# Row transposes spread among the input transposes of a chunked gated scan

**Profile.** The page is one execution under the profiler, slowest core; times in us unless marked ns, Lnnn a source line. Parts: engine busy times, 40 slices in busy tenths (PEclk is TensorE's granted clock), DMA queues, the critical chain, the costliest instruction groups (busy, mean ns, idle before and its releaser), DMA issues.

```text
span 1353.0 us, 28082 instructions
## 1 busy us (share of the span) xinstructions
PE 1246.9 (92%) x9337; PEld 1166.9 (86%) x9339; DVE 796.0 (59%) x2113; ACT 736.5 (54%) x1305; POOL 374.0 (28%) x521
## 2 busy tenths in 40 slices
PE   4777679967999999999999998999999999999997
PEld 4766558744999999999999996999999999999996
DVE  4888877777566566656666666443355535335332
ACT  6999646552667666766666665443344434334332
POOL 0000000002444354445444432222222222222222
PEclk7999876668999999999999999999999999999999
DMA  6778423202122222223132211722133313111111
GB/s 233 252 292 280 174 90 94 94 2 79 56 79 71 73 78 73 76 74 99 52 105 75 79 40 55 211 76 74 46 101 99 107 47 107 47 43 41 43 39 46
DMA packets 58398, 128.59 MB, mean 95 GB/s; under 512 B 7766, under 2 KB 33631, under 8 KB 58304
## 3 DMA queue, kind: packets, MB, share of 16 engines
q1 hardware_dynamic: 39088, 74.08, 16.1%
q0 software_dynamic: 18224, 53.02, 12.4%
q10 hardware_dynamic: 992, 0.28, 0.1%
HBM read 94.09 MB, written 35.10 MB: 95 GB/s over the span
## 4 chain that ended last, share of the span: by engine, by line
PE 82%; DVE 9%; issue 3%; ACT 3%; DMA 1%; DVEq 0%; POOL 0%; POOLq 0%; ACTq 0%; SPq 0%
PE ps L1038 12%; PE ps L1042 12%; PE ps L1039 12%; PE ps L1077 12%; PE ps L1062 6%; PE ps L1063 6%; PE ps L1061 6%; PE ps L1076 5%; PE ps L1024 3%; PE ps L931 3%; PE ps L866 2%; DVE arena L1393 2%; PE ps L918 2%; DVE arena L1226 1%; PE ps L850 1%
## 5 line engine op out<-in xcount | busy, mean ns | idle before, releaser
L1038 PE MATMUL ps<-xTh,w1h 128*128 128x256 f32 x1312 | 376.0, 287 | 4.3 <-issue 2.7
L1042 PE MATMUL ps<-xTl,w1h 128*128 128x256 f32 x1312 | 372.6, 284 | 0.2 <-DVE xTl L1613 0.2
L1039 PE MATMUL ps<-xTh,w1l 128*128 128x256 f32 x1312 | 372.2, 284 | 0.0
L1728 DVE SCALAR_TENSOR_TENSOR hidl<-ps,hidh 128x512 fp32r<-128x512 f32 x328 | 225.8, 691 | 226.4 <-ACT hidh L724 225.1
L724 ACT ACTIVATE hidh<-ps 128x512 fp32r<-128x512 f32 x328 | 195.1, 596 | 246.1 <-PE ps L1042 246.1
L1038 PEld LDWEIGHTS ps<-xTh,w1h 128*128 128x128 f32 x1312 | 252.0, 192 | 5.4 <-issue 3.1
L1039 PEld LDWEIGHTS ps<-xTh,w1l 128*128 128x128 f32 x1312 | 252.5, 192 | 1.7
L1042 PEld LDWEIGHTS ps<-xTl,w1h 128*128 128x128 f32 x1312 | 252.5, 192 | 0.4 <-DVE xTl L1613 0.4
L1077 PE MATMUL ps<-w2hl,hidh 128*128 128x512 f32 x672 | 239.0, 399 | 0.1
L1061 PE MATMUL ps<-w2hl,hidh 128*128 128x264 f32 x640 | 184.6, 288 | 0.0
L1062 PE MATMUL ps<-w2hl,hidh 128*128 128x264 f32 x640 | 182.6, 285 | 0.0
(11 more groups left out here) (313 smaller groups left out, 2007.7 us busy)
## 6 DMA issues: line engine op xcount, KB each, us to landing
w1st<-in_moe_w_dram SPq DMA_DIRECT2D x20, 1024.0 KB, 5.3
w2room<-in_moe_w_dram SPq DMA_DIRECT2D x19, 1024.0 KB, 5.7
xrow<-y_rows POOLq DMA_DIRECT2D x43, 258.0 KB, 3.2
arena<-in_r_gate_dram SPq DMA_DIRECT2D x19, 512.0 KB, 4.7
arena<-in_i_gate_dram SPq DMA_DIRECT2D x19, 512.0 KB, 6.1
arena<-in_x_dram SPq DMA_DIRECT2D x19, 512.0 KB, 6.5
h_rows<-w2room POOLq DMA_DIRECT2D x9, 1024.0 KB, 5.9
y_rows<-arena SPq DMA_DIRECT2D x7, 258.0 KB, 5.7
```

Of the source, the lines that this page charges most:

```text
L1038: pe.matmul(o, wh, xTh[:, hf, :], start=(hf == 0), stop=False)
L1039: pe.matmul(o, wl, xTh[:, hf, :], start=False, stop=False)
L1042: mm = pe.matmul(o, wh, xTl[:, hf, :], start=False, stop=(hf == HB - 1))
L1728: dve.scalar_tensor_tensor(out=hidl[:, 2 * fp:2 * fp + 2, :].rearrange("p c t -> p (c t)"), in0=bank(fp), scalar=0.0, in1=hidh[:, 2 * fp:2 ...
```

**Old kernel.**

| what | value |
|---|---|
| time, median of 3 runs | 1357.72 us (1356.41 to 1983.83) |
| the profiled execution | 1354.45 us, span 1353.0 us |
| TensorE busy | 1246.9 us (92%) |
| VectorE busy | 796.0 us (59%) |
| ScalarE busy | 736.5 us (54%) |
| granted TensorE clock, mean | 0.944 |
| VectorE busy from 75 to 90 us | 13.73 of 15 us |
| ScalarE busy from 75 to 90 us | 14.01 of 15 us |
| TensorE busy from 75 to 90 us | 10.94 of 15 us |
| DMA share from 75 to 90 us | 0.82, 295 GB/s |

**Computes.**

```python
sig_r, sig_i = sigmoid(r_gate), sigmoid(i_gate)
a_t = exp(8.0 * sig_r * log(clip(sigmoid(a_param), 1e-6, 1 - 1e-6)))
x_gated = sqrt(maximum(1 - a_t * a_t, 1e-6)) * sig_i * x
for t in range(S):                      # per sequence
    h = a_t[:, t] * h + x_gated[:, t]
    y[:, t] = h
logits = y.reshape(N, D) @ w_gate       # N = 10112 tokens, E = 8 experts
# then: first mixture of experts (capacity N // E), second one (argmax, softmax weight)
```

**Patch.** TensorE's stage s no longer turns the first half of its own chunk; that is done at the end of stage s - 1 (by stage 0 itself for the first chunk). The row groups of chunk s - 1 are set between the input transposes: groups 0 and 1 ahead of x of the second half, group 2 behind it, groups 3 to 5 behind r of the next chunk's first half, and i and x of that half last. VectorE copies group 0 ahead of the second scan half, groups 1 and 2 behind it, and groups 3 to 5 behind the second half's gates. The last chunk's rows go to a buffer of their own, in room of the gated input that is unused by then, and its copies wait neither for the store nor for the logits of the chunk before.

```diff
+        last_rows = parts["gx"][:, 0:LAST_TILES * HB * RW]
+        last_rowbuf = last_rows.rearrange("p (t h c) -> p t h c", h=HB, c=RW)
...
                 pool.dma_start(h_rows[ds(s * CW, tiles * P), :].rearrange("(t p) c -> p t c", p=P),
-                               stored_rows[:, 0:tiles, :]).then_inc(rows_stored, 16)
+                               last_rows.rearrange("p (t c) -> p t c", c=HB * RW)[:, :, E:E + D]
+                               if isinstance(s, int) and s == NS - 1 else stored_rows[:, 0:tiles, :]
+                               ).then_inc(rows_stored, 16)
...
-            def turn_inputs(s, j, n):
+            def turn_input(s, j, n, a):
...
             def stage(s, par, tiles):
-                for j, n in loads(tiles):
-                    turn_inputs(s, j, n)
-                if not (isinstance(s, int) and s == 0):
-                    rows_and_logits(s - 1, CHUNK, 0, GROUPS)
+                earlier = not (isinstance(s, int) and s == 0)
+                later = not (isinstance(s, int) and s == NS - 1)
+                (j0, n0), (j1, n1) = loads(tiles)
+                if not earlier:
+                    for a in range(3):
+                        turn_input(s, j0, n0, a)
+                turn_input(s, j1, n1, 0)
+                turn_input(s, j1, n1, 1)
+                if earlier:
+                    rows_and_logits(s - 1, CHUNK, 0, 2)
+                turn_input(s, j1, n1, 2)
+                if earlier:
+                    rows_and_logits(s - 1, CHUNK, 2, 3)
+                if later:
+                    turn_input(s + 1, j0, LOAD, 0)
+                if earlier:
+                    rows_and_logits(s - 1, CHUNK, 3, GROUPS)
+                if later:
+                    turn_input(s + 1, j0, LOAD, 1)
+                    turn_input(s + 1, j0, LOAD, 2)
...
                 if earlier:
+                    copy_rows(s - 1, CHUNK, 0, 1)
                     scan_half(s - 1, 1 - par, CHUNK, 1)
+                    copy_rows(s - 1, CHUNK, 1, 3)
                 for hf in range(HB):
                     gate(s, par, j1, n1, hf)
                 if earlier:
-                    copy_rows(s - 1, CHUNK, 0, GROUPS)
+                    copy_rows(s - 1, CHUNK, 3, GROUPS)
                     logits(s - 1, CHUNK)
...
             def last_copies(first, last):
                 for g, group in enumerate(LAST_GROUPS[first:last], first):
                     dve.wait_ge(row_T, GROUPS * (NS - 1) + g + 1)
-                    if g == 0:
-                        dve.wait_ge(logits_made, NS - 1)
-                        dve.wait_ge(rows_stored, 16 * (NS - 1))
                     n = len(group)
                     t0, hf = group[0][1], group[0][0]
-                    rows = rowbuf[:, t0, :, :] if n == HB else rowbuf[:, t0:t0 + n, hf, :]
+                    rows = last_rowbuf[:, t0, :, :] if n == HB else last_rowbuf[:, t0:t0 + n, hf, :]
```

More of the change, by code:

```diff
@@ L78, in gated_scan_two_moes @@
     HALF_TOK = S
+    LAST_TILES = NT - CHUNK * (NS - 1)
     SEQ_CHUNK, SEQ_AT = HALF_TOK // CW, HALF_TOK % CW
@@ L201, in gated_scan_two_moes @@
         stored_rows = w2room[:, 0:CHUNK * HB * RW].rearrange("p (t c) -> p t c", c=HB * RW)[:, :, E:E + D]
+        assert NS % 2 == 0 and LAST_TILES * HB * RW <= HB * CW
+        last_rows = parts["gx"][:, 0:LAST_TILES * HB * RW]
+        last_rowbuf = last_rows.rearrange("p (t h c) -> p t h c", h=HB, c=RW)
         fold_from = [w1st[:, :, :].rearrange("p h f -> p (h f)").rearrange("p (c d) -> p c d", d=D), w2st[:, :, :]]
@@ L373, in gated_scan_two_moes @@
         assert all(len(row_groups(t)) == GROUPS for t in tiles_of)
-        LAST_TILES = tiles_of[-1]
         LAST_GROUPS = [((0, 0), (0, 1), (0, 2)), ((1, 0), (1, 1), (1, 2)), ((0, 3), (0, 4), (0, 5)),
@@ L838, in _ @@
             pe.wait_ge(consts_ready, 1)
-            def turn_inputs(s, j, n):
+            def turn_input(s, j, n, a):
+                loaded, free, done = ((r_loaded, r_free, r_T), (i_loaded, i_free, i_T), (x_loaded, x_free, x_T))[a]
                 k = 1 if isinstance(s, int) and s == 0 else s + 1
                 u = units_before(s) + j * HB
[L843 to L851, removed]
+                pe.wait_ge(loaded[j], 16 * k)
+                for hf in range(HB):
+                    pe.wait_ge(free, u + hf + 1)
+                    turned = bank(2 * a + hf)[:, 0:n * P].rearrange("c (p t) -> c t p", t=n)
+                    for t in range(n):
+                        mm = pe.transpose(turned[:, t, :], rows_in[:, j, a, t, hf * P:(hf + 1) * P], ident[:, :])
+                    mm.then_inc(done, 1)
             ones4 = onesb[:, :].unsqueeze(1).to_broadcast([P, 4, P])
@@ L1324, in _ @@
             dve.wait_ge(row_copied, GROUPS * (NS - 1) + len(LAST_GROUPS) + 2)
-            dve.tensor_tensor(L[:, CHUNK * (NS - 1):NT, :], row_logits[0][:, 0:tiles_of[-1], :],
-                              row_logits[1][:, 0:tiles_of[-1], :], ALU.add).then_inc(logits_made, 1)
+            dve.tensor_tensor(L[:, CHUNK * (NS - 1):NT, :], last_rowbuf[:, :, 0, 0:E],
+                              last_rowbuf[:, :, 1, P:RW], ALU.add).then_inc(logits_made, 1)
             dve.wait_ge(logits_made, NS)
```

**After the run.** About level: a run takes 0.37% more time than it did.

The changed kernel takes 1359.62 us (median of 7 runs, 1358.57 to 1363.99) against 1355.51 us before (7 runs): the ratio is 1.0037, with a 95% interval of 1.0021 to 1.0053. One of the seven runs before, at 1983.83 us, was in a slow state, and the ratio leaves it out. The changed kernel is 4 to 5 us slower (4.1 by the medians, 0.37% by the ratio), where I had forecast 7.5 us less. In the two profiled executions the last logits of the scan are begun at 172.97 us in place of 169.16, so 3.8 us of the 5.2 us between the spans (1358.2 and 1353.0) arise in the scan. The first gather of the experts starts at 330.76 in place of 325.94 us.

A forecast was written before the change was run, and what follows sets the result against it. ScalarE and VectorE were taken to set the scan's pace together, ScalarE's work then bounding each chunk. Gains of 7.6 + 1.6 = 9.2 us at most, about 7.5 taken, gave 1350 us, range 1345 to 1357.

The forecast's parts named there:

- ScalarE would lose its wait for the next chunk's first transposes: Scan, ahead of ScalarE's table load: turning the next first half early removes nearly all of a 7.6 us wait.
- ScalarE's own work would set a chunk of 13.45 us: Scan, each chunk: ScalarE's work, about 13.45 us, sets the period; VectorE, at some 13 us, has little room beside it.
- A store lands 5.9 us after its issue, just before the first row copy is due: Scan, each chunk: store issued at 100.41 lands at 106.3 us (5.9 us median); first gates end at 106.67 us.
- the closeness of copy and store: Scan, first row copy near the store of the rows before: 1.7 us taken off, leaving about 7.5 of 9.2 us.
- The last chunk's own buffer would give 1.6 us: End of the scan: the last chunk's own row buffer removes 1.6 us in which its copies waited for the store.
- The way to a slower kernel: Scan: crowded store lands 2 us late for first row copy; VectorE's chunk about 15 us, kernel 1362 us; no separate chance given.

**Why the prediction was wrong.**

The main cause is the wait of the first row copy for the store of the chunk before. The changed kernel copies row group 0 on VectorE ahead of the second scan half, 5.8 us after that store's issue, and the store takes 7.5 us to land. VectorE stands for 1.2 to 2.0 us in each of seven chunks, 11.5 us over the scan. With a second row buffer, and all else as in the changed kernel but for one load of weights that comes later, this wait was zero and the kernel took 1347.6 us in place of 1359.6, 0.55% faster than the kernel before. So the wait cost about 12 us, and turned a gain of 7 to 8 us into a loss of 4 to 5.

The forecast was 1350 us, 7.5 us less than before: 7.6 us of a wait of ScalarE and 1.6 us at the last chunk, less 1.7 us because the first row copy would come close to the store.

Point by point:

- **ScalarE would lose its wait for the next chunk's first transposes, 7.6 us.** Right as far as it goes: ahead of the table load 0.4 us of idle time are left. But the order of the work was not its only source: 4.5 of the 7.6 us (2.16 and 2.30) stood in two chunks in which TensorE's granted clock had fallen (0.89 from 45 to 60 and from 105 to 120 us, 1.00 between). The kernel before with only the last chunk's buffer changed had one such wait, of 2.30 us, so their number changes from run to run; how much of the gain is the clock's is not shown. And the wait did not go away in the changed kernel. It came back at another instruction, where ScalarE waits 11.0 us (1.7 us before) for the gates of a VectorE that runs late. With the second row buffer, that wait is again 1.7 us.
- **ScalarE's own work would set a chunk of 13.45 us.** Right, where the store is out of the way: with the second row buffer, and with the loads held back, scan inputs follow one another by 13.4 us. The changed kernel had 14.95 us over five chunks, the kernel before 14.35.
- **A store lands 5.9 us after its issue, just before the first row copy is due.** This is the step that failed. The copy was due 5.8 us after the issue, where I had worked out 6.3, so its place alone would have made it wait some 0.1 us. But 5.9 us was the landing time under the old order of loads. The change itself lengthened it to 7.5 us, since the earlier transposes free the input buffers and so send the next loads out 0.7 to 1.6 us behind the store, where it had been 1.7 to 3.5 us. I named these earlier loads, and the sum took off 1.7 us in all for the closeness of copy and store; the wait came to 11.5 us, and that is the term that was mis-sized. Holding just those loads back, so that they started 4.5 us behind the store, brought the landing to 5.0 us, the wait to zero and the time to 1351.6 us, 0.3% faster than the kernel before. Leaving out half of the load bytes without moving the loads brought the landing to 6.4 us, and half of the wait (5.6 us) remained. The Trainium skill (DMA: Bandwidth & Descriptors, section "Issuing engines are not separate DMA queues") says that transfers started by different engines run on the same 16 DMA engines and interleave; the trace agrees, with 1.12 MB of loads passing beside one store until its landing, in place of 0.25 MB.
- **The last chunk's own buffer would give 1.6 us.** Wrong, it gives nothing that can be measured. Put alone into the kernel before, it gave a ratio of 0.9994 (0.9979 to 1.0008). The store had been the last of two waits that ended almost together: without it the copies wait for TensorE's row groups, ahead of which TensorE had stood idle for 3.3 us, and which it turns at a falling clock (granted 0.67 from 158 to 162 us of the kernel before, and 0.50, the 1.2 GHz level, from 162 to 166 us). The stretch from the first input product to the second went from 6.27 to 6.09 us.
- **The way to a slower kernel.** I had described it as it came: the store crowded by the loads, 2 us late for the first copy, 1362 us. The copy waited 1.6 us per chunk and the time was 1359.6 us; counted from the 1355.5 us that the kernel before takes by its seven runs, and not from the first three, that forecast is 1360. The mechanism of this rival was right; the failure was to leave it outside the stated range (1345 to 1357 us) while the old trace left a margin of some 0.4 us (store landed at 106.3 us, first copy due at 106.67 us), under a store that the change would crowd.

That the copy's place ahead of the store's landing, and not the new order on TensorE, is to blame is shown a second time: with only the copy of group 0 moved behind the second scan half, the wait for the store fell to 1.8 us and the kernel took 1353.5 us (0.9977, 0.9962 to 0.9993).

Some of the difference lies behind the scan. From the last logits to the experts' first gather the profiled executions of the kernel before and of the five kernels with the same output took 156.2 to 158.3 us, and from there to the end 1027.0 to 1032.3 us, with no pattern that follows the changes. What sets these differences stays open.

**What to carry to other kernels.**

When work is moved to an earlier place, look up every wait it carries along: a wait that cost nothing at the old place because it had 3 to 4 us of slack can end last at the new one. Do not take the length of a transfer from the old profile if the change also moves the transfers that run beside it; leave a margin, give the buffer a twin, or hold the loads back. And a wait that ends almost together with another is worth only the difference between the two.

**What was not expected of the hardware.**

A store of 1 MB from the GpSimd queue took 5.0, 5.9 or 7.5 us from issue to landing (medians), the longer the sooner the 1.5 MB of loads from another queue started behind it: 4.5 to 5.4 us (one chunk of the run with held loads, 60.66 to 61.56 us against the store's issue at 56.15), 1.7 to 3.5 us, and 0.7 to 1.6 us. Between the kernels of the first and the last of these times nothing else was changed; the one in the middle is the kernel before, whose order of work differs as well. The size of the loads counted too: with half of their bytes at the early moment it was 6.4 us, 1.1 us less of the 2.5 that lie between the early and the late moment.
